# Two late stores of G for each chunk of batch 0, where there was one

## What was changed

The store number j of the loop is issued once `3 + j // 2` chunks of h are done, where it was `j + 3`. Every other line is the same: the order of the stores, the semaphores they raise, and the store of half of `wp` behind store 7.

```diff
             for j in range(14):
                 n = (j + 4) % 14
-                pool.wait_ge(h_full, j + 3)
+                pool.wait_ge(h_full, 3 + j // 2)
                 done = top_stored if n < 4 else late_stored[n // 2 - 2]
                 store_g(pool, STEPS + n).then_inc(done, 16)
                 if j in (4, 5):
                     store_g(pool, STEPS + 10 + j).then_inc(x_place_stored, 16)
                 if j == 7:
                     store_wp(1)
```

## What the kernel has to compute

```python
scores  = scale * x @ state.T          # per batch (8) and head (8); S=512, Ns=32, D=64
xread   = softmax(scores) @ state
scores2 = scale * state @ x.T
sread   = softmax(scores2) @ x
t = concat([xread, sread])             # 4608 tokens x 512
h = relu(t @ w_in)                     # d_ff 2048
y = (h * h) @ w_out                    # 512
out = ((y @ w1) * (y @ w2)) @ w3 @ w_out2
```

## Where the time went without the edit

| what | value |
|---|---|
| time, median of 3 runs | 1162.98 us (1162.51 to 1163.26) |
| time of the profiled execution | 1162.6 us |
| its span in the trace | 1160.8 us |
| TensorE busy (share of the span) | 1156.9 us (100%) |
| VectorE, ScalarE, GpSimd busy | 750.6, 516.1, 103.3 us |
| DMA, mean over the span | 194 GB/s |
| granted clock of TensorE | 1.0 |

### Its profile

How to read it: one execution, slowest core, us unless ns; L and a number is a source line. 1 busy time by engine, 2 the same in 40 slices (tenths; PEclk the granted TensorE clock), 3 DMA queues, 4 the chain that set the end, 5 groups by cost and what they waited for, 6 DMA issues and landing times.

```text
span 1160.8 us, 16369 instructions
## 1 busy us (share of the span) xinstructions
PE 1156.9 (100%) x6089; PEld 961.5 (83%) x6089; DVE 750.6 (65%) x1107; ACT 516.1 (44%) x896; POOL 103.3 (9%) x146
## 2 busy tenths in 40 slices
PE   9999999999999999999999999999999999999999
PEld 7878878788887878878889988888888888888888
DVE  6887777584856758476544656875686568654562
ACT  5785555454545545454443422352245224522242
POOL 0002112121211212021000000000000000000000
PEclk9999999999999999999999999999999999999999
DMA  9799964544543453442213168466846674655354
GB/s 335 242 352 297 312 224 154 171 145 160 167 161 119 132 202 127 145 158 96 82 46 145 72 238 304 158 220 240 305 151 235 241 305 152 231 197 209 154 218 163
DMA packets 66397, 225.22 MB, mean 194 GB/s; under 512 B 6816, under 2 KB 10400, under 8 KB 58144
## 3 DMA queue, kind: packets, MB, share of 16 engines
q1 hardware_dynamic: 51184, 171.46, 41.5%
q0 software_dynamic: 15152, 52.96, 13.4%
HBM read 162.53 MB, written 61.87 MB: 193 GB/s over the span
## 4 chain that ended last, share of the span: by engine, by line
PE 100%; DVE 0%; issue 0%
PE ps_y L867 56%; PE ps_h L867 29%; PE ps_t L867 10%; PE ps_y L944 1%; PE ps_t L914 1%; PE ps_t L890 1%; PE ps_t L904 1%; PE ps_y L959 1%; PE ps_t L944 0%; PE ps_h L944 0%; PE ps_y L924 0%; PE ps_y L1000 0%; DVE stT L1864 0%; DVE v_hi L1526 0%
## 5 line engine op out<-in xcount | busy, mean ns | idle before, releaser
L867 PE MATMUL ps_y<-v_hi,X_hi 128*128 128x512 f32 (+1 forms) x572 | 218.0, 381 | 0.0
L867 PE MATMUL ps_y<-v_lo,X_hi 128*128 128x512 f32 (+1 forms) x572 | 215.7, 377 | 0.0
L867 PE MATMUL ps_y<-v_hi,X_lo 128*128 128x512 f32 (+1 forms) x572 | 215.7, 377 | 0.0
L1529 DVE TENSOR_TENSOR t<-t 128x512 f32<-128x512 f32 (+1 forms) x144 | 95.2, 661 | 133.6 <-ACT t L1323 133.6
L1323 ACT ACTIVATE t<-ps_h 128x512 f32<-128x512 f32 (+1 forms) x144 | 82.6, 573 | 172.8 <-PE ps_h L867 172.1
L867 PE MATMUL ps_y<-X_hi,s_odd 128*128 128x512 f32 x448 | 140.6, 389 | 0.0
L1227 ACT CAST v_hi<-t 128x512 fp32r<-128x512 f32 (+1 forms) x144 | 86.2, 599 | 107.9 <-DVE t L1529 103.3
L1529 DVE TENSOR_TENSOR v_lo<-t,v_hi 128x512 fp32r<-128x512 f32 (+1 forms) x144 | 95.5, 663 | 54.0 <-ACT v_hi L1227 42.4
L867 PEld LDWEIGHTS ps_y<-v_hi,X_hi 128*128 128x128 f32 x572 | 107.4, 188 | 26.0 <-issue 6.3
L867 PEld LDWEIGHTS ps_y<-v_hi,X_lo 128*128 128x128 f32 x572 | 107.4, 188 | 20.1
L867 PEld LDWEIGHTS ps_y<-v_lo,X_hi 128*128 128x128 f32 x572 | 107.4, 188 | 19.0
(11 more groups left out here) (274 smaller groups left out, 2092.5 us busy)
## 6 DMA issues: line engine op xcount, KB each, us to landing
top<-s_scratch SPq DMA_DIRECT2D x16, 1792.0 KB, 7.2
s_odd<-s_scratch SPq DMA_DIRECT2D x16, 1792.0 KB, 7.3
GA<-w_scratch SPq DMA_DIRECT2D x19, 1024.0 KB, 5.0
raw<-g_scratch SPq DMA_DIRECT2D x64, 256.0 KB
GB<-w_scratch SPq DMA_DIRECT2D x9, 1024.0 KB, 7.1
x_f<-in_x_T SPq DMA_DIRECT2D x32, 256.0 KB, 4.6
raw<-in_moe_w_in SPq DMA_DIRECT2D x32, 256.0 KB
x_t<-in_x_tok SPq DMA_DIRECT2D x8, 1024.0 KB, 5.7
```

The costliest lines, as they stand in the source:

```text
L867: mm = nc.tensor.matmul(dst, w, m, start=first and n == 0, stop=last and n == 2, skip_group_check=onto)
L1529: return nc.vector.tensor_tensor(dst, a, b, op)
```

## A guess before measuring

The prediction took TensorE to bound the kernel where the change acts. It summed 1163.0 + 1.4 (late loads) - 0.3 (gain) to 1164.1 us, with a range of 1162.2 to 1167.3 us.

## Timing with the edit

Slower: a run takes 0.51% more time than it did.

| | before | changed |
|---|---|---|
| time, median | 1162.74 us (1162.0 to 1163.3, 4 runs) | 1169.03 us (1168.0 to 1169.8, 4 runs) |
| span of the profiled execution | 1160.8 us | 1166.9 us |
| TensorE busy | 1156.9 us | 1159.4 us |
| mean granted clock | 1.000 | 0.997 (0.997 to 0.999 in the four runs) |

The ratio is 1.0051, with a 95% interval of 1.0039 to 1.0064.

A forecast was written before the change was run, and what follows sets the result against it.

The forecast's parts named there:

- TensorE bounds the kernel there: From 85 to 95 us TensorE is busy for all 10.00 us at the full granted clock.
- SyncE's wait for the stores of `e_raw`: Before loading x, SyncE waits 7.8 us; most would go, but it ends in no TensorE wait: at most 0.5 us gained.
- Late pieces in ScalarE's order that delay chunk 4: w_out pieces that ScalarE awaits until 90.01 land later, delaying chunk 4 of batch 0: 1 to 1.5 us lost once.
- two stores more, 1 MB: Added stores in the queues by the time the awaited w_out pieces load; all ahead of them would be 3.3 us.
- The estimate of 1.5 to 2 us for the delay: Delay of the w_out pieces issued at 82.92 by the added stores, before subtracting the slack.
- Shared between the queues: Stores and loads share DMA, so the w_out pieces are delayed an estimated 1.5 to 2 us, not the whole 3.3.
- The slack of half a microsecond ahead of y(4): Chunk 4's low part is done near 96.2, TensorE's weights for it load at 96.70: about half a microsecond to spare.
- the sum: The forecast time: 1163.0 + 1.4 - 0.3, so 1164.1 us.
- Later loads go out singly and should be in time: Loads after the pieces issued at 82.92 go out some 4 us apart and should not be late.
- The way to be slower that the prediction named: All 3.3 us of added stores ahead of the pieces, later w_out and G a microsecond late: 1166.5 us; slower by over 0.2%: 0.28.

## Looking back

### Why the prediction missed: the volume beside the loads, and the clock

The main cause: the stores that the change brings forward delay the loads that ScalarE needs next. Its three waits for pieces of w_out and G between the work on chunks 3 and 4 of batch 0 grew from 3.76 to 8.70 us, the Relu of chunk 4 behind them was late, and TensorE stood idle for 3.58 us with the PSUM bank not free; then it ran 5.7 us at the 1.2 GHz level and lost 2.8 us more. That is 6.4 us, in an execution whose span was 6.1 us longer. With each store cut to half its bytes at the same pace the kernel took 1161.97 us, no longer than the kernel before, so it is the volume. What is open is how the loss splits between idle time and clock in a typical run: an execution of the changed kernel with a mean clock of 0.999, against 0.997, was only 0.5 us shorter.

- TensorE bounds the kernel there, and SyncE's wait for the stores of `e_raw` could give half a microsecond at most: not contradicted. The wait of 7.8 us is gone from the trace of the changed kernel, x of batch 1 was loaded at 110.32 and not 112.06, and no gain is seen.
- Late pieces in ScalarE's order that delay chunk 4: right, down to the chunk.
- The prediction took the pieces that ScalarE waits for to be those issued at 82.92, and counted "two stores more, 1 MB" in the queues beside them. This step failed. SyncE's loads run a ring of eight ahead; the pieces issued at 82.92 were cast from 96.43 on, and the two of w_out awaited at 90.01 and 91.83 had been issued from 78.06. In the changed kernel the piece of G that ended the last wait was issued at 79.28 and landed 18.26 us later. By 92.5 us, 4 MB of stores were issued where 1.5 MB had been, the two of `e_raw` among them, which the count left out: 2.5 MB more, or 7 us at 350 GB/s (the rate there; an estimate). The cast of that piece came 4.7 us later (97.65 for 92.98), or 5.2 us measured from the first store. The estimate of 1.5 to 2 us for the delay was too small by a factor of about three.
- "Shared between the queues" was taken to about halve the delay, and this the runs don't refute. The 5.2 us are three quarters of the 7 us of the stores issued by 92.5; counted to the landing at 97.54 they are 6 MB and not 1.5, so 13 us, and 5.2 is four tenths of it. It was the volume that was too small. The Trainium skill, "DMA: Bandwidth & Descriptors", section "Queues, rings and completion order", says that each DMA engine takes turns between the queues that have work. By that rule a queue of stores that is kept full takes more of the turns than one that runs dry some of the time. The runs agree with sharing (no delay is left with half the bytes) but do not show the turns themselves.
- The slack of half a microsecond ahead of y(4) was about right, but the gap came ahead of h(6), which waits for the same Relu. It had 1.25 us: before, the Relu ended at 94.09 and the first weights for h(6) were loaded at 95.34. The Relu came 4.67 us later (98.17 for 93.50), or 5.2 us by the pace of TensorE, which was half a microsecond ahead in that execution; less the 1.25 us that is 3.9, and the weight loads waited 4.01 us, the matmuls 3.58.
- The clock was left out of the sum. In the profiled execution it cost 2.8 us, nearly as much as the gap. Sixteen matmuls (3.6 us) added where the gap was: the changed kernel took 1167.18 us instead of 1169.03, with the granted clock at 1.000, and the kernel before with them took 1166.10 us.
- "Later loads go out singly and should be in time" was wrong as well. In the changed kernel ScalarE waited for two more pieces of w_out (1.66 us until 102.86 and 0.76 until 106.18), where it had waited for neither; this opened no gap in TensorE. With the old pace up to 7 chunks and two stores per chunk from there, the kernel took 1166.66 us: a piece of w_out issued at 111.61 landed 16.98 us later, and ScalarE waited 5.46 us for it.
- The way to be slower that the prediction named, 3.3 us of stores ahead of the pieces, the later pieces late by a microsecond, and 1166.5 us in all, was the right way with too little volume and no clock in it.

With the stores of `e_raw` and `wp` issued at their old chunks and all else in pairs, the kernel took 1167.02 us; with only the first four stores in pairs 1164.93 us. By the medians the first pairs cost about 2 us, the further pairs about 2, and the stores that ride along about 2. The first two of these steps are just clear of the intervals; the last is not (ratios of 1.0043 and 1.0051, each uncertain by over 0.1%).

### What to carry to other kernels

Where the DMA share is near 1.0, pacing decides whom the queue delays, not how much it carries: count all bytes that will be issued before the needed load *lands*, riders included, take their time as a bound (13 us here for a delay of 5.2), and start from the load's own issue, found in the chain of waits or by counting back through the ring, not from the last issue seen before the wait. And look whether a gap of TensorE brings the clock down: the one here (3.58 us) cost 6.4 us in its execution, nearly twice its length; several shorter gaps with about the same sum of waits at the weight loads (3.81 us for 4.01) cost only themselves (3.8 us).

### What the hardware showed beyond that

- A load of 256 KB took 18.26 us to land beside the backlog, and two others 17.74 and 16.98 us. The same 2 MB of stores by 92.5 us went with waits of 5.05 us as four whole stores and of 2.16 us as eight half ones; the halves came later in that stretch (1 MB of 2 by 88 us, where the whole ones had sent all 2). Why the halves gave less than the 3.76 us of the kernel before, with 1.5 MB, stays open.
- The clock fell in the execution with one gap of 3.58 us (4.01 at the weight loads) and not in one whose gaps were 1.37, 1.00, 0.44 and 1.00 us at the weight loads.
- The landing time under a backlog is not steady: with the stores at the same pace the three waits of ScalarE were 8.70 us in one execution and 5.65 us in another.
